# Expert pieces of 222, 270 or 342 tokens in place of 270 or 342, with three copies of a piece's code

### What does this kernel compute?

```python
attn = ...                                  # 4 x 8 heads, 576 tokens, width 64; x is (2304, 512)
logits = x @ w_gate                         # 8 experts
expert_idx = np.argmax(logits, axis=1)      # one expert for each token
gate_w = softmax(logits)[np.arange(N), expert_idx]
for e in range(8):
    mask = expert_idx == e
    xe = x[mask]
    h = np.maximum(xe @ w1[e], 0.0)         # 512 -> 1024
    out[mask] = gate_w[mask, None] * (h @ w2[e])    # 1024 -> 512
a = out @ w_a                               # 512 -> 1536
b = out @ w_b
return a * b @ w_out                        # 1536 -> 512
```

### What was edited?

One constant changes. From it follow the routing's table (one more comparison and three counts of pieces for each expert) and, on TensorE, ScalarE and VectorE, a third copy of a piece's code, with 222 columns, behind a third branch for each expert. The gathers, the transposes and the buffers keep 342 rows.

```diff
-SIZES = [270, 342]
+SIZES = [222, 270, 342]
 NT = SIZES[-1]
```

### What does the profiler show before the change?

How to read it: one execution, slowest core, us unless ns; L and a number is a source line. 1 busy time by engine, 2 the same in 40 slices (tenths; PEclk the granted TensorE clock), 3 DMA queues, 4 the chain that set the end, 5 groups by cost and what they waited for, 6 DMA issues and landing times.

```text
span 1083.7 us, 19028 instructions
## 1 busy us (share of the span) xinstructions
PE 995.1 (92%) x6776; PEld 875.9 (81%) x6777; DVE 479.9 (44%) x992; ACT 441.2 (41%) x782; POOL 300.2 (28%) x210
## 2 busy tenths in 40 slices
PE   4999999999941999899989899999999999999996
PEld 3666666666730999899989899999999999999995
DVE  6888888888841234443434433212212212222211
ACT  5877777777820245444434442112112121121110
POOL 4444534454411704555444530000100100100101
PEclk9999999999975899999999999999999999999998
DMA  4121323132506435444555540001000000000000
GB/s 177 64 90 69 115 97 110 55 129 84 200 22 65 154 114 191 167 147 160 192 201 201 211 146 30 2 29 30 30 1 30 29 0 29 29 0 0 30 1 29
DMA packets 39062, 93.75 MB, mean 87 GB/s; under 512 B 11960, under 2 KB 29112, under 8 KB 34416
## 3 DMA queue, kind: packets, MB, share of 16 engines
q1 hardware_dynamic: 25680, 54.41, 14.3%
q0 software_dynamic: 8160, 32.72, 9.6%
q10 hardware_dynamic: 5184, 6.10, 1.6%
HBM read 78.49 MB, written 14.72 MB: 86 GB/s over the span
## 4 chain that ended last, share of the span: by engine, by line
PE 57%; issue 3%; DVE 3%; DMA 2%; ACTq 1%; ACT 1%; SPq 0%; POOL 0%; DVEq 0%; POOLq 0%
PE bank L1004 14%; PE bank L1006 14%; PE bank L1005 14%; PE bank L1127 5%; PE bank L1129 5%; PE bank L1128 4%; DVE weights_lo L1228 1%; PE bank L1062 1%; DMA tile_y<-ordered_yT 1%; DMA rows<-token_rows,next_window_tokens 1%; ACTq L959 1%; DVE h_lo L1240 0%; ACT h_hi L1171 0%; DMA next_window_tokens<-ordered_tokens 0%; ACTq L1188 0%
## 5 line engine op out<-in xcount | busy, mean ns | idle before, releaser
L1004 PE MATMUL bank<-tile_y_hi,weights_hi 128*128 128x384 f32 x576 | 194.2, 337 | 3.2 <-DVE tile_y_lo L1252 3.2
L1005 PE MATMUL bank<-tile_y_lo,weights_hi 128*128 128x384 f32 x576 | 194.3, 337 | 0.0
L1006 PE MATMUL bank<-tile_y_hi,weights_lo 128*128 128x384 f32 x576 | 194.1, 337 | 0.0
L1267 DVE TENSOR_TENSOR ab<-bank,a_sb 128x384 f32<-128x384 f32 x72 | 40.1, 557 | 301.8 <-ACT a_sb L1200 301.8
L1200 ACT COPY a_sb<-bank 128x384 f32<-128x384 f32 x72 | 34.5, 479 | 318.4 <-PE bank L1006 318.4
L1392 POOL DMA_INDIRECT out<-out_sb,token_at x18 | 17.7, 982 | 396.6 <-DVE out_sb L1260 340.7
L484 ACT ACTIVATE exp<-scores,negmax_tau 128x576 f32<-128x576 f32 x144 | 103.3, 744 | 47.6 <-DVE negmax_tau L580 46.7
L580 DVE TENSOR_REDUCE negmax_tau<-scores 128x1 f32<-128x576 f32 x144 | 105.1, 755 | 21.8 <-PE scores L334 20.6
L1004 PEld LDWEIGHTS bank<-tile_y_hi,weights_hi 128*128 128x128 f32 x576 | 108.5, 188 | 6.0 <-DVE tile_y_lo L1252 3.3
L273 POOL TENSOR_TENSOR qk_lo<-raw_qk,qk_hi 128x704 fp32r<-128x704 f32 (+2 forms) x45 | 74.8, 1663 | 138.6 <-ACT qk_hi L505 138.6
L1005 PEld LDWEIGHTS bank<-tile_y_lo,weights_hi 128*128 128x128 f32 x576 | 108.6, 188 | 3.2
(11 more groups left out here) (178 smaller groups left out, 1950.5 us busy)
## 6 DMA issues: line engine op xcount, KB each, us to landing
weights_raw<-in_w SPq DMA_DIRECT2D x10, 2048.0 KB, 8.8
weights_raw<-in_w POOLq DMA_DIRECT2D x10, 2048.0 KB, 7.8
raw_qk<-in_qk SPq DMA_DIRECT2D x15, 1040.0 KB, 5.1
values<-in_vg SPq DMA_DIRECT2D x16, 392.0 KB, 3.2
tile_y<-ordered_yT SPq DMA_DIRECT2D x6, 768.0 KB, 4.7
token_rows<-work SPq DMA_DIRECT2D x16, 256.0 KB, 2.5
ordered_yT<-y ACTq DMA_DIRECT2D x7, 540.0 KB, 4.2
ordered_yT<-y ACTq DMA_DIRECT2D x2, 684.0 KB, 4.6
```

Source lines behind the costliest of these rows:

```text
L1004: nc.tensor.matmul(out, wh, ah, start=first, stop=False)
L1005: nc.tensor.matmul(out, wh, al, start=False, stop=False)
L1006: return nc.tensor.matmul(out, wl, ah, start=False, stop=last)
L1267: nc.vector.tensor_tensor(g[f % 2][:, :], b_ps[f % 2], a_sb[f % 2][:, :], ALU.mult).then_inc(s_g, 1)
```

### How long did it take before?

| what | value |
| --- | --- |
| median of three runs | 1082.52 us |
| the profiled execution's own time | 1085.32 us |
| its span | 1083.7 us |
| TensorE matmul, busy | 995.1 us (92%) |
| VectorE, busy | 479.9 us (44%) |
| ScalarE, busy | 441.2 us (41%) |
| GpSimd, busy | 300.2 us (28%) |
| granted TensorE clock, mean | 0.972 of full speed |

### What did the forecast say?

TensorE was taken to bound the expert stage: 12 us saved by three narrower pieces, less a third to a half and under 2 us for the branch, left about 6 us, so 1076 us, range 1064 to 1090 us.

### Did it help?

Slower: a run takes 0.55% more time than it did.

The changed kernel takes 1088.37 us (median of six runs, 1087.06 to 1092.29); the kernel before, on the same chip, 1082.59 us (six runs, 1080.64 to 1084.88). The ratio is 1.0055, with a 95% interval of 1.0036 to 1.0075: the change makes the kernel about 6 us slower. The two profiled executions differ by less, 1085.32 and 1088.89 us, because the profiled execution of before was longer than each of those six.

What follows compares the result with a forecast made beforehand.

Steps and rivals of the forecast that it cites:

- the third branch in eight experts: Expert stage: the added third branch, run in each of eight experts, was counted as costing under 2 us in all.
- 104 ns for a matmul of 222 columns: Expert pieces on TensorE: 0.44 ns per column gives about 104 ns; a piece of 192 matmuls saves about 4.0 us.
- The count of three pieces: Expert stage: at most five of seven 270-column pieces can shrink to 222; three were taken, saving 12 us.
- The rival that I feared: TensorE's narrow 32-bit matmuls may not keep the pace: about 1156 us for three pieces; no chance of its own given.
- Its 253 ns: Time per 222-column matmul at the transposes' slope of 1.14 ns per column, 25 us more for each piece.
- TensorE set the pace of the expert stage: Expert stage: TensorE was taken as the limit, with the next expert's weight splits close behind it.
- a third to a half of the gain: Expert stage: this share of the 12 us was counted as lost to waits for the next expert's weight splits.

### Why was the prediction wrong?

I had forecast 1076 us, 6 us faster; it became 1088.37 us, about 6 us slower (ratio 1.0055, 1.0036 to 1.0075).

**The main cause: the code of the third copy on TensorE.** A third copy that is there and never run, ahead of the other two, made the kernel before slower by 0.71% (1087.59 against 1079.61 us); on TensorE alone by 0.80% (1089.28 against 1079.78); on ScalarE and VectorE alone by 0.01% (1079.40); and the third branch with no copy behind it by nothing (1079.54 against 1079.61). So TensorE's copy alone brings a loss of 8.0 to 9.5 us; the arithmetic and the branch, the other engines' code and the narrow pieces are not needed for it.

**How it costs.** In the changed kernel TensorE stood still for 6.78 us ahead of the first piece and for 4.44 us ahead of the third, where the kernel before waited 1.17 us (for VectorE) and 0.41 us. Both waits came with packets of instructions of about 16 KB, two beside each. With the unused copy on TensorE alone, as in the changed kernel, five such packets came over queue 8 during the experts in place of three; with it on ScalarE and VectorE alone it stayed at three. The first wait comes wherever a copy lies ahead of the one that the first piece uses: with the two copies of the kernel before in the other order it was 6.66 us. The second comes on the first way round to the next expert, with three copies and not with two; which part of the loop it waits for was not tried. After that lap nothing more had to be loaded: from 420 to 620 us queue 8 carried nothing, though all three copies ran. The Trainium skill, "Runtime: NRT & Kernel Launch", section "Instruction fetch mechanics", says that instructions are fetched ahead only in sequence, in blocks of 16 KiB, and that a taken branch to a block outside the loaded ones must fetch it first; the packets beside these waits agree. The section gives TensorE a store of 128 KiB, which would be eight such blocks, and elsewhere speaks of a window of two; the laps over three copies without a packet agree with the first and not with the second.

The second wait cost more than its own length. In the windows view (stretch, its us, busy us and count of PE, PEld, DVE, ACT and POOL, granted TensorE clock, DMA share, GB/s), the changed kernel in the wait and in the half piece behind it:

```profile
411.00:415.30 4.30, 0.00 (x0) 0.00 (x0) 0.00 (x0) 1.36 (x2) 3.25 (x3) 0.84 0.58 173
415.30:429.00 13.70, 13.67 (x99) 13.67 (x100) 3.37 (x8) 4.45 (x10) 10.22 (x6) 0.80 0.27 79
```

and the kernel before in the same half piece:

```profile
407.40:420.40 13.00, 12.59 (x98) 12.38 (x99) 3.53 (x8) 5.50 (x12) 12.02 (x7) 1.00 0.33 97
```

While TensorE stood idle, the granted clock fell, and in the half piece behind the wait it was 0.80 on average, that is, part of the stretch at 1.2 GHz instead of 2.4 GHz: half a piece of 222 columns took 13.7 us where half a piece of 270 had taken 13.0 us.

**The step that failed.** I put under 2 us on "the third branch in eight experts". For the branch that was right; I priced the jump and not the code that it jumps over, although the change was said to add a copy of a piece's code and the page listed a queue for instructions. This one term measured 8.0 to 9.5 us in place of under 2.

**The term that was mis-sized.** I took 104 ns for a matmul of 222 columns from the slope between 270 and 342 columns, 4.0 us a piece. It took 112 ns (VectorE's results every 1.34 us, twelve matmuls each), so 13 ns x 192 = 2.5 us a piece, 7.5 us for three in place of 12. The count of three pieces was right. The rival that I feared, that narrow 32-bit matmuls fall to the pace of the transposes, did not come true. Its 253 ns was also put together wrongly: it is the transposes' slope times 222 columns, without the rest of their 258 ns at 86 columns, and it set the length of records against a distance between starts.

**The part given back, and the premise behind it.** I let TensorE set the pace of the expert stage, with the next expert's weight splits close behind, and counted a third to a half of the gain as lost to those splits. The traces show the whole gain gone. From the first matmul of the third piece to that of the ninth, six pieces of which three became narrow, TensorE took 177.4 us before and 174.2 us in the changed kernel; with the unused copy in the same place, and no narrow piece, it took 173.4 us (171.4 us with it on TensorE alone), with it last 170.3 us, and with the 222 copy last 174.4 us. So against kernels with the same waits the three narrow pieces saved nothing of their 7.5 us. Each of these is one profiled execution; the whole times show no clear gain either: as ratios to the kernel before, 1.0055 against 1.0071 and 1.0080 with the copy first, and 1.0060 against 1.0038 with it last, each good to 0.2 or 0.3%. That is 1.7 and 2.7 us for the narrow pieces with the copy first, and 2.4 us against them with it last.

What the rows show in place of TensorE's pace is a loop that runs past TensorE once for each expert. SyncE starts the transfer of the first half of the next expert's weights when VectorE's four splits are done; the row numbers for the next gathers, sent behind it, land just after it; then GpSimd gathers the rows and runs its four splits; VectorE's first split is held until 1.1 us after GpSimd's last one; and VectorE's other three release SyncE's next transfer. One lap in the timelines of SyncE, GpSimd and VectorE, at the seventh piece, first of the kernel before, where it has 270 columns, then of the changed kernel, where it has 222:

```profile
518.09 0.34 SPq L1027 DMA_DIRECT2D weights_raw<-in_w  x1
...
532.48 9.44 POOL L1328 TENSOR_TENSOR weights_lo<-weights_raw,weights_hi 128x1024 fp32r<-128x1024 f32 x4
...
537.67 5.35 DVE L1228 TENSOR_TENSOR weights_lo<-weights_raw,weights_hi 128x1024 fp32r<-128x1024 f32 x1
...
547.78 0.35 SPq L1027 DMA_DIRECT2D weights_raw<-in_w  x1
```

```profile
521.38 0.34 SPq L1027 DMA_DIRECT2D weights_raw<-in_w  x1
...
531.72 1.06 POOL L1337 DMA_INDIRECT rows<-token_rows,next_window_tokens  x1 [14.79 <-DMA next_window_tokens<-ordered_tokens]
...
551.08 0.34 SPq L1027 DMA_DIRECT2D weights_raw<-in_w  x1
```

In the second lap GpSimd's splits run from 535.91 to 545.27 us and VectorE's first split from 539.27 to 546.36 us. Both laps take 29.7 us, though the second piece is narrower. VectorE's first split was held like this for seven of eight experts before and for five of eight in the changed kernel. The Trainium skill, "SBUF — State Buffer", section "Who interferes with whom", says that VectorE and GpSimd share one pair of ports under an exclusive lock; a split held until the other engine's last one agrees with it. Six laps, from 427.18 to 605.75 us before and from 434.21 to 610.16 us in the changed kernel, took 178.6 and 176.0 us, and 172.1 to 175.9 us in the other kernels, with narrow pieces or without. In the seventh piece TensorE waited for this loop itself: 2.94 us for gathered rows, and from its first matmul to that of the next piece it took 30.13 us, where the pieces of 270 columns before had taken 26 to 31 us. That the loop is what keeps the narrow pieces from paying is read from these rows; no run made the loop shorter.

### What carries over to other kernels?

A copy of unrolled code behind a run-time branch is not free for the engines that jump over it: count the instructions that lie between the branch and its target, and look at the instruction queues of the page and at the waits for "issue" at the first entry of each copy and at the first way round the loop. If copies are worth it, put the one that runs first right behind the loop's head: turning round the two copies of the kernel before cost 0.25% (1082.44 against 1079.61 us). With the narrow pieces the place brought nothing. To price a specialised copy, add it first with a condition that is never true: that run measures its cost without its gain.

Before work is taken off the engine that looks busiest, look for a loop of transfers and other engines that closes past it: if the distance from one of its transfers to the next is the same in short and in long pieces, shorter pieces will not pay until that loop is shorter.

### What did the runs show of the hardware that was not expected?

- An engine that waits for its code shows no releaser: it looks like 4.4 to 6.8 us of "issue" on TensorE, with only a few packets, under 0.3% of the DMA time, to point to it.
- Matmuls of 222, 270 and 342 columns follow each other every 112, 125 and 157 ns: 0.27 ns for each column between the first two, 0.44 ns between the last two. What keeps the narrow ones from less was not tried.
- A weight split of VectorE that starts while GpSimd runs its four ends about 1.1 us after GpSimd's last one, however early it started; between the four it gets no turn. In the changed kernel it was 7.09 us long in the seventh piece, and 1.22 us in the third, where GpSimd was done 3.3 us before it began.
